# The first expert's w2 in two halves, with its parts made between the relu chunks

### What is the reference?

```python
x = attention(q, k, v)                      # 2304 tokens x 512
e_idx = np.argmax(x @ w_gate + modality_bias[modality_id], axis=1)
for e in range(8):
    mask = e_idx == e
    h = np.maximum(x[mask] @ w1[e], 0.0)    # w1[e]: 512 x 1024
    out[mask] = gate_w[mask, None] * (h @ w2[e])   # w2[e]: 1024 x 512
h = out @ w_in                              # 512 x 1024
sm = softmax(h); solu = h * sm
ln = (solu - mean) / sqrt(var + 1e-6) * g_ln
result = ln @ w_out
```

### What was edited?

w2 of the first expert is no longer loaded whole into `raw`. Its first half of columns goes into the memory of `e`, as soon as the gathered rows of x have landed, with no wait on w1; its second half goes into the first half of `raw`, after w1's last low part as before. Each half has a semaphore of its own. ScalarE rounds half 0, makes relu chunks 0 to 5, rounds half 1, and makes chunks 6 and 7. VectorE makes relu chunks 0 and 1, subtracts half 0, makes chunks 2 to 7, and subtracts half 1. A transferred row is now 1 KB long where it was 2 KB. The counts on `w2_in` are lowered to fit.

```diff
-def first_high(act, raw, hi, half, done):
-
-    src = raw[:, :].rearrange("p (c f) -> p c f", f=hi.shape[2])
-    act.activation(half_of(hi, half), half_of(src, half), ACT.Copy).then_inc(done, 1)
+def half_at(room, w):
+
+    return room.rearrange("p (c f) -> p c f", f=w.shape[2] // 2)
+
+
+def first_high(act, src, hi, half, done):
+
+    act.activation(half_of(hi, half), src, ACT.Copy).then_inc(done, 1)
...
+        w2_room = [half_at(e[:, :, :].rearrange("p u f -> p (u f)"), w2_hl[0]),
+                   half_at(raw[:, 0:FC * D // 2], w2_hl[0])]
...
-            load(0, w2, w2_in, w1_split, 1)
+            ex = sp.value_load(g["expert_i"][0:1, 0:1], min_val=0, max_val=E - 1)
+            for half in range(2):
+                if half:
+                    sp.wait_ge(w1_split, 1)
+                src = w2[ex].rearrange("(c p) f -> p c f", p=P)
+                sp.dma_start(w2_room[half], half_of(src, half)).then_inc(half_in[half], 16)
...
             x_parts(lambda u: turn_about[u], X0)
-            act.wait_ge(w2_in, 16)
-            for half, done in enumerate((first_rounded, w2_rounded)):
-                first_high(act, raw, w2_hl[0], half, done)
-            h_parts(lambda f: turn_about[(H0 + f) % RING], H0, range(FC))
-            round_weights(1, w1_hl, w1_in, w1_rounded)
+            act.wait_ge(half_in[0], 16)
+            first_high(act, w2_room[0], w2_hl[0], 0, first_rounded)
+            h_parts(lambda f: turn_about[(H0 + f) % RING], H0, range(0, 6))
+            act.wait_ge(half_in[1], 16)
+            first_high(act, w2_room[1], w2_hl[0], 1, w2_rounded)
+            h_parts(lambda f: turn_about[(H0 + f) % RING], H0, range(6, FC))
+            round_weights(1, w1_hl, w1_in, 32, w1_rounded)
...
             dve.wait_ge(w1_rounded, 1)
-            first_low(dve, raw, w1_hl, 1, w1_split)
-            dve.wait_ge(first_rounded, 2)
-            first_low(dve, raw, w2_hl, 0, first_split)
+            first_low(dve, half_of(w1_raw, 1), w1_hl, 1, w1_split)
+            for f in range(FC):
+                if f == 2:
+                    dve.wait_ge(first_rounded, 2)
+                    first_low(dve, w2_room[0], w2_hl, 0, first_split)
+                h_part(lambda f: turn_about[(H0 + f) % RING], f, H0)
             dve.wait_ge(w2_rounded, 1)
-            first_low(dve, raw, w2_hl, 1, w2_split)
-            for f in range(FC):
-                h_part(lambda f: turn_about[(H0 + f) % RING], f, H0)
+            first_low(dve, w2_room[1], w2_hl, 1, w2_split)
             normalise_rows(1)
             passes(dve, body)
```

More of the change, by code:

```diff
@@ L931, in half_of, with first_low @@
     return w[:, :, half * n:(half + 1) * n]
-def first_high(act, raw, hi, half, done):
-    src = raw[:, :].rearrange("p (c f) -> p c f", f=hi.shape[2])
-    act.activation(half_of(hi, half), half_of(src, half), ACT.Copy).then_inc(done, 1)
-def first_low(dve, raw, w, half, done):
-    src = raw[:, :].rearrange("p (c f) -> p c f", f=w[0].shape[2])
-    dve.tensor_tensor(half_of(w[1], half), half_of(src, half), half_of(w[0], half).bitcast(F32), ALU.subtract).then_inc(done, 1)
+def half_at(room, w):
+    return room.rearrange("p (c f) -> p c f", f=w.shape[2] // 2)
+def first_high(act, src, hi, half, done):
+    act.activation(half_of(hi, half), src, ACT.Copy).then_inc(done, 1)
+def first_low(dve, src, w, half, done):
+    dve.tensor_tensor(half_of(w[1], half), src, half_of(w[0], half).bitcast(F32), ALU.subtract).then_inc(done, 1)
 def stage_b(nc, bank, x_all, x_rows, g):
@@ L950, in stage_b @@
     mod_b = g["mod_b"]
+    w1_raw = g["raw"][:, :].rearrange("p (c f) -> p c f", f=F)
     tail_ps = bank[2][:, 0, 0:B // 2 * E].rearrange("p (k e) -> p k e", e=E)
@@ L1020, in _ @@
             ex = sp.value_load(g["expert_i"][0:1, 0:1], min_val=0, max_val=E - 1)
-            sp.dma_start(g["raw"][:, :].rearrange("p (c f) -> p c f", f=F),
-                         g["w1"][ex].rearrange("(c p) f -> p c f", p=P)).then_inc(g["w1_in"], 16)
+            sp.dma_start(w1_raw, g["w1"][ex].rearrange("(c p) f -> p c f", p=P)).then_inc(g["w1_in"], 16)
             sp.wait_ge(g["rows_out"], ROWS_OUT)
@@ L1129, in _ @@
             dve.wait_ge(g["first_rounded"], 1)
-            first_low(dve, g["raw"], g["w1_hl"], 0, g["first_split"])
+            first_low(dve, half_of(w1_raw, 0), g["w1_hl"], 0, g["first_split"])
             dve.wait_ge(gates_done, 1)
@@ L1146, in _ @@
             for half, done in enumerate(("first_rounded", "w1_rounded")):
-                first_high(act, g["raw"], g["w1_hl"][0], half, g[done])
+                first_high(act, half_of(w1_raw, half), g["w1_hl"][0], half, g[done])
         @block.tensor
@@ L1202, in stage_c @@
         e = sb("e", [P, 2, F])
+        w1_raw = raw[:, :].rearrange("p (c f) -> p c f", f=F)
+        w2_room = [half_at(e[:, :, :].rearrange("p u f -> p (u f)"), w2_hl[0]),
+                   half_at(raw[:, 0:FC * D // 2], w2_hl[0])]
         o = e[:, :, 0:D]
@@ L1210, in stage_c @@
         w2_rounded, w2_split = sem("w2_rounded"), sem("w2_split")
+        half_in = [sem(f"w2_half{half}_in") for half in range(2)]
         ids_set, ids_kept = sem("ids_set_c"), sem("ids_kept")
@@ L1269, in _ @@
             end = passes(sp, lambda m, last: last or load_next(m + 2))
-            hold(sp, (w1_in, end * 16 + 32), (w2_in, end * 16 + 32))
+            hold(sp, (w1_in, end * 16 + 32), (w2_in, end * 16 + 16))
         @block.gpsimd
@@ L1327, in _, with round_weights @@
         def _(act):
-            def round_weights(n, w, loaded, rounded):
+            def round_weights(n, w, loaded, count, rounded):
                 new = is_new(act, n)
                 with act.If_ne(act.to_reg(new), 0):
-                    act.wait_ge(loaded, n * 16 + 16)
+                    act.wait_ge(loaded, count)
                     act.activation(w[0][:, :, :].rearrange("p c f -> p (c f)"), raw[:, :], ACT.Copy).then_inc(rounded, 1)
                 with act.Else():
-                    act.wait_ge(loaded, n * 16 + 16)
+                    act.wait_ge(loaded, count)
                     act.nop().then_inc(rounded, 1)
@@ L1379, in body @@
                     x_parts(lambda u: taken_up(X + u), base + X)
-                    round_weights(m + 1, w2_hl, w2_in, w2_rounded)
+                    round_weights(m + 1, w2_hl, w2_in, m * 16 + 16, w2_rounded)
                 exp(0)
@@ L1387, in body @@
                 if not last:
-                    round_weights(m + 2, w1_hl, w1_in, w1_rounded)
+                    round_weights(m + 2, w1_hl, w1_in, m * 16 + 48, w1_rounded)
                 result(0)
```

### What did one profiled run look like?

The page is one execution under the profiler, slowest core; times in us unless marked ns, Lnnn a source line. Parts: engine busy times, 40 slices in busy tenths (PEclk is TensorE's granted clock), DMA queues, the critical chain, the costliest instruction groups (busy, mean ns, idle before and its releaser), DMA issues. The chain is left out here.

```text
span 1073.1 us, 20908 instructions
## 1 busy us (share of the span) xinstructions
PE 920.9 (86%) x6119; PEld 789.7 (74%) x6119; DVE 743.0 (69%) x3272; ACT 560.1 (52%) x1305; POOL 349.6 (33%) x381
## 2 busy tenths in 40 slices
PE   5888888888888888886239999999999999999985
PEld 3767667767676667665138898989898888889874
DVE  5999999999999999996833625353443535253533
ACT  5899899998989899995121212221221214221211
POOL 4444455554446666652110011111111111441101
PEclk9999999999999999999569999999999999999997
DMA  3024222111422222100230010101000002200000
GB/s 108 24 61 139 61 61 61 49 45 39 129 61 61 62 60 61 26 14 4 103 112 9 15 43 11 32 10 32 20 22 20 22 27 93 98 32 24 10 10 9
DMA packets 45963, 50.38 MB, mean 47 GB/s; under 512 B 24369, under 2 KB 32561, under 8 KB 45874
## 3 DMA queue, kind: packets, MB, share of 16 engines
q1 hardware_dynamic: 42514, 38.06, 12.0%
q0 software_dynamic: 3360, 11.30, 3.2%
HBM read 76.99 MB, written 10.63 MB: 82 GB/s over the span
## 5 line engine op out<-in xcount | busy, mean ns | idle before, releaser
L294 POOL TENSOR_TENSOR rests<-score,side 128x576 f32<-128x576 f32 x144 | 203.2, 1412 | 217.3 <-ACT side L354 217.3
L554 PE MATMUL bank<-v_sb,prob_t 128*128 128x146 f32 (+1 forms) x1440 | 231.2, 297 | 0.0
L431 DVE MAX8 cand<-score 128x8 f32<-128x82 f32 (+1 forms) x1008 | 218.9, 234 | 0.0
L554 PEld LDWEIGHTS bank<-v_sb,prob_t 128*128 128x128 f32 (+1 forms) x1440 | 194.4, 190 | 21.3
L537 PE MATMUL bank<-ident,prob 128*128 128x128 f32 x720 | 114.3, 286 | 73.4 <-DVE prob L475 72.1
L537 PEld LDWEIGHTS bank<-ident,prob 128*128 128x128 f32 x720 | 78.4, 143 | 123.5 <-DVE prob L475 123.3
L354 ACT ACTIVATE side<-score,bounds 128x576 f32<-128x576 f32 x144 | 111.8, 776 | 30.2 <-DVE bounds L470 30.2
L475 DVE SCALAR_TENSOR_TENSOR prob<-score,bounds,prob 128x576 f32<-128x576 f32 x144 | 115.3, 801 | 0.2
L525 PE MATMUL bank<-k_sb,q_sb 64*128 64x288 f32 (+1 forms) x576 | 112.5, 434 | 3.0 <-ACT score L346 3.0
L365 ACT ACTIVATE prob<-score,neg_max 128x576 f32<-128x576 f32 x144 | 109.5, 760 | 0.3 <-ACT neg_max L360 0.2
L447 DVE MAX8 top<-rests 128x8 f32<-128x576 f32 x144 | 107.0, 743 | 0.9 <-POOL rests L294 0.9
(11 more groups left out here) (186 smaller groups left out, 1824.6 us busy)
## 6 DMA issues: line engine op xcount, KB each, us to landing
raw<-w SPq DMA_DIRECT2D x22, 2048.0 KB
vg_sb<-v_g SPq DMA_DIRECT2D x16, 328.0 KB, 3.7
q_sb<-q_t SPq DMA_DIRECT2D x16, 320.0 KB, 3.0
x_rows<-x_all SPq DMA_DIRECT2D x16, 292.0 KB
k_sb<-k_t SPq DMA_DIRECT2D x16, 288.0 KB, 3.4
v_sb<-v SPq DMA_DIRECT2D x32, 128.0 KB, 2.3
raw<-w_in SPq DMA_DIRECT2D x1, 2048.0 KB, 9.0
raw<-w_out SPq DMA_DIRECT2D x1, 2048.0 KB, 9.8
```

What stands on the lines that cost most here:

```text
L294: pool.tensor_tensor(rests[:, s % 2, :], score[:, s % SB, :], side[:, s % 2, :], ALU.mult).then_inc(rested, 1)
L431: ins = dve.max(cand[:, sa % 2, 8 * n:8 * n + 8], score[:, sa % SB, CUTS[n]:CUTS[n + 1]])
L554: ins = pe.matmul(out_ps[s % 2], prob_t[0:k, s % 2, c, :], v_sb[s // NT][0:k, c, :], start=(c == 0), stop=(c == KC - 1))
```

### How fast was the old version?

| what | us |
|---|---|
| median of 3 runs | 1074.66 (1074.33 to 1075.66) |
| the profiled execution, its own time | 1074.85 |
| its span in the profile | 1073.1 |
| TensorE matmul busy | 920.9 (86%) |
| VectorE busy | 743.0 (69%) |
| ScalarE busy | 560.1 (52%) |
| w_out's load, 2048 KB, issue to landing | 9.8 |
| a load of v, 128 KB in 256-byte pieces, issue to landing | 2.3 |

### What did the forecast say?

The prediction took the stretch to be bound by TensorE's wait on w2's transfer, rounding and subtractions, not its own work. 12.15 us of idle time and 2.0 us of clock made a 14.2 us shift: 1060.4 us, between 1059.2 and 1062.6.

### Did it help?

The edit saved 1.2% of the run time.

| | us |
|---|---|
| before, median of the executions beside it | 1074.93 (1074.33 to 1075.66) |
| changed, median of 4 | 1061.63 (1061.12 to 1062.75) |
| ratio | 0.9875, interval 0.9861 to 0.989 |
| profiled execution of the changed kernel, and its span | 1062.07, 1060.4 |

What follows compares the result with a forecast made beforehand.

Steps and rivals of the forecast that it cites:

- the mechanism that was predicted: At the fifth relu chunk: w2's transfer, rounding and subtractions leave the chain, so TensorE's idle 12.15 us goes.
- its chain of reasons: Before the fifth relu chunk: early half 0, shorter half 1 and bank releases at 552 and 554.8 let TensorE run through.
- The forecast of the transfers: w2's first expert: half 0 asked some 6 us earlier, in by 545 to 546; half 1 in at 552 to 553.
- the slack: ScalarE after relu chunk 5: it wants half 1 at about 555, which leaves 2 us after its landing.
- The prediction's way to a slower kernel: w2's half 1: 1 KB pieces land 15 us late, clock falls to 0.50, about 1077 us; chance of slower 0.01.
- The term that was mis-sized: Last four relu chunks: 48 matmuls take 5.8 us instead of 7.84, without the half-clock start; 2.0 us more goes.
- All later passes shift by 14.2 us: Everything behind w2's products: it depends on no more than the order, so all later passes shift by 14.2 us.
- the 2.0 for the clock: Last four relu chunks: 2.0 us saved since they no longer start at a granted clock of 0.50 after the pause.

### Why was the prediction right, and which term was mis-sized?

**The main cause: TensorE no longer stands for 12.15 us behind w2's parts.** In the kernel before, the fifth of the eight relu chunks needed a place in the ring of four PSUM halves, and the release of that place stood, on ScalarE and VectorE, behind the work on w2: 10.25 us of transfer, 1.92 of rounding and 4.49 of subtractions. In the changed kernel, all eight chunks run without a pause and the products of w2 start at 559.55 us instead of 572.99, 13.44 earlier. The median went from 1074.93 to 1061.63 us, by 13.3. This is the mechanism that was predicted.

**The order carries most of it, the early half the rest.** With only the order changed, w2 still loaded whole at the old time, the kernel took 1066.01 us beside 1075.55: 9.5 us of gain. With only the halves and the early transfer, in the old order, it took 1069.29: 6.3 us. Both together took 1061.81 beside the same 1075.55, 13.7 us less; the two shorten the same wait, so their gains don't add up. Counted second, the order is still worth 7.5 us and the early half 4.2. The prediction had both in its chain of reasons but gave neither a share. The reason lies in who needs what: the chunks need nothing of w2, and the 10.25 us transfer fits under the 14 us in which TensorE makes them. What the order alone leaves is a pause of 4.60 us before w2's products, where the changed kernel has 0.98 us, and a restart at half clock (13.18 us for 96 matmuls, where 11.64 are taken at full clock). The early half removes these 3.6 and 1.5 us: its low part is ready at 553 us, over 6 us before it is needed. The medians differ by 4.2 us and not by 5.1, and the spans of the two profiles by 3.3, since the clock was later in the profile of the changed kernel: its eight chunks took 14.12 us instead of 13.64, and one group of the last pass 8.43 instead of 7.42.

**The forecast of the transfers held.** Half 0 was expected at 545 to 546 and had landed by 544.87; it was asked for at 539.65, 7.3 us before the transfer of the kernel before, where the prediction said some 6, and was rounded from 544.87 on and not near 547. Half 1 was expected at 552 to 553 and landed at about 553.3; ScalarE came for it at 556.06, after chunk 5, so the slack was 2.8 us where 2 were forecast. The prediction's way to a slower kernel, rows of 1 KB that land so slowly that half 1 comes 15 us late, did not show: 1024 KB took 5.2 and 6.5 us.

**The term that was mis-sized is the clock's.** The prediction's sum was 12.15 us of idle time and 2.0 us for the last four chunks at full clock instead of half, 14.2 in all. The last four did run at full clock (72 matmuls in 8.40 us from 550.10 on). But the sum silently took it that the first four would keep the 7.5 us they had in the profile of before, and there the clock had happened to rise early, 3.5 us after the first matmul. In the profile of the changed kernel it rose after 5.7 us, and the eight chunks took 14.12 us, against 7.48 + 7.84 = 15.32 before: a gain of 1.2 us, not 2.0. In a second profile of the unchanged kernel before, the rise came after 5.9 us, so a late rise needs no change; whether the change makes it likelier, two profiles of the changed kernel (5.7 and 6.1 us) don't show. In the kernel before, a late rise in the first four chunks cost the end nothing, since TensorE then waited for w2 all the same: in that second profile these chunks took 8.53 us instead of 7.48, the pause shrank from 12.15 to 10.94, and the fifth chunk started 19.47 us after the first, not later than the 19.63 of the first profile. The change put these chunks on the path, and with them this wandering cost. The 12.15 us are thus themselves the reading of one execution. The page "TensorE: Matmul & The Clock Gate" of the Trainium skill, section "What's actually happening", says that the number of matmuls at the low clock varies from run to run and shouldn't be fitted. These traces agree, with 16 to 28 matmul records before the rise over six profiles; but where the section has the moment vary by 500 ns to either side, here it lay anywhere from 3.5 to 6.1 us after the first matmul, and the measurement decides.

**"All later passes shift by 14.2 us" was nearly so.** The lead was 13.45 us where the first pass begins its products with w_in and grew to 13.75 by the start of the last pass's. Then one group of 24 matmuls of the last pass took 8.43 us instead of 7.43: over the 10 us from about its start the granted clock was 0.73 (0.84 before), and it rose 5.7 us after the group's first matmul instead of 3.5. The spans end 12.7 us apart. A second pair of profiles shows the same, 8.50 and 7.38. Its spans are only 10.9 us apart: from the first chunk to the first product of w2 the changed kernel gained 12.5 us there instead of 13.35, and it began that chunk 0.5 us later than the kernel before, where it had been 0.1 earlier; single profiles of these kernels differ by that much. Whether the shift of the whole program brings this about, or chance, was not settled. That it isn't always so is hinted at by the eight executions of the changed kernel: four with a mean granted clock of 0.972 took 1061.9 to 1062.8 us, four with 0.975 took 1061.1 to 1061.7. Both profiles are of the former, none of the latter.

So in the first pair of profiles, of the 14.2 us forecast, 12.15 came as said, 1.2 of the 2.0 for the clock came, 0.4 came on top in small pieces, and 1.0 went in the last pass: 12.7 us between the spans. The medians, with the quicker executions in them, are 13.3 apart. The forecast of 1060.4 us was 1.2 us too low, within its range of 1059.2 to 1062.6: 0.9 us since the gain was smaller, the rest since the kernel before came out 0.3 us slower with the further execution (1074.93, not 1074.66).

### What carries over to other kernels?

When an engine that empties a ring also prepares something for a later product, put the emptying first: here the producer waited 12.15 us for a release that needed nothing of what stood in front of it, and the order alone was worth 9.5 of 13.7 us. Memory that is used only later in a pass is room for an early transfer, worth here the remaining 4.2 us. When a gain is added up from one profile, ask of each stretch that comes onto the path whether its clock was a lucky draw: a stretch that was hidden behind a wait may cost more than it showed.

### What did the runs show of the hardware?

The clock's rise from 1.2 to 2.4 GHz came 3.5 to 6.1 us after the first matmul of the same instruction stream, over six profiles; each us later costs about 0.45 us here, since a matmul is issued each 0.213 us at the low clock and each 0.118 us at the high one. After a pause of 4.60 us, during which the records still showed a granted clock of 1.00, TensorE went on at 0.51 for the next 3.5 us. And halving the length of a transferred row from 2 to 1 KB cost little, as far as these runs show (none moved one half in rows of 2 KB): 1024 KB landed in 5.2 us alone and in 6.5 us beside part of a gather, where the whole 2048 KB in rows of 2 KB had taken 10.25.
